# Sink values with one whole stationary square, the turn of x one step later, the first mask ahead of the query split

### What is the reference?

```python
scores = scale * np.matmul(q, k.transpose(0, 1, 3, 2))      # 2 x 8 heads, 768 x 768, head_dim 64
keep = (pos[None, :] < n_sink) | ((rel >= 0) & (rel < window))   # n_sink 4, window 128
scores = np.where(keep, scores, -1e9)
a = np.exp(scores - max); a = a / (a.sum(-1) + 1e-9)
x = (a @ v)                                     # to 2 x 768 x 512
h = np.maximum(x @ w_in, 0.0)                   # 1024 columns: u and v, 512 each
v_n = (v - mu) / np.sqrt(var + 1e-6)
v_s = np.einsum('ts,bsd->btd', w_spatial, v_n) + b_spatial[None, :, None]
x = (u * v_s) @ w_out
u = x + (np.maximum(x.T @ w_tok1, 0.0) @ w_tok2).T   # tokens, per batch
out = u + np.maximum(u @ w_ch1, 0.0) @ w_ch2         # channels, 1536 wide
```

### What was edited?

The two half products of a group's sink values become one product with the whole 128 x 128 square as weights. The turn of x goes one step later on all engines. The first queries' load moves from ScalarE's queue to SyncE's, behind the first keys; VectorE makes the first mask without the first half's query split in the middle, splits that half after it, and the second half after the first masked score. GpSimd's split of the first sink keys waits for the second masked score.

```diff
--- before.py
+++ after.py
@@ -65,7 +65,7 @@
 
 
 def x_turn_step(t):
-    return H * t + H - 1 + VALUE_LAG + 2
+    return H * t + H - 1 + VALUE_LAG + 3
 
 
 GENERAL_STEP = H
@@ -456,6 +456,7 @@
                         replace_x((g - 3) // 2)
 
             sp.dma_start(k_raw[:, 0, 0:256], kT[0, :, 0:256]).then_inc(s_first_k, 16)
+            sp.dma_start(q_raw[:, 0, 0:256], qT[0, :, 0:256]).then_inc(s_first_q, 16)
             sp.dma_start(k_raw[:, 0, 256:512], kT[0, :, 256:512]).then_inc(s_k[0], 16)
             sp.dma_start(q_raw[:, 0, 256:512], qT[0, :, 256:512]).then_inc(s_q[0], 16)
             load_qk(1)
@@ -543,6 +544,8 @@
                 pool.wait_ge(s_ks, 16 * (b + 1))
                 if b:
                     pool.wait_ge(scored, b * NT * H)
+                else:
+                    pool.wait_ge(masked_ready, 2)
                 pool.tensor_scalar(k_hi[:, :, P:P + SINKS], ks_raw[:, :, :], 1.0, 1.0, ALU.mult, ALU.mult).then_inc(ks_high_done, 1)
                 pool.wait_ge(ks_high_done, b + 1)
                 pool.tensor_tensor(k_lo[:, :, P:P + SINKS], ks_raw[:, :, :], k_hi[:, :, P:P + SINKS], ALU.subtract)\
@@ -704,7 +707,6 @@
                     ins.then_inc(g_pt_ready, 1)
 
             act.dma_start(par_i[:, :], params).then_inc(s_par, 16)
-            act.dma_start(q_raw[:, 0, 0:256], qT[0, :, 0:256]).then_inc(s_first_q, 16)
             for half in range(2):
                 k_first(half)
                 q_first(half)
@@ -790,7 +792,6 @@
                 done(dve.tensor_copy(par_f[:, 1:4:2], par_i[:, 1:4:2].bitcast(I32)))
                 done(dve.scalar_tensor_tensor(out=par, in0=par_f[:, 1:4:2], scalar=4294967296.0, in1=par_f[:, 0:4:2],
                                               op0=ALU.mult, op1=ALU.add))
-                q_first(0)
                 dve.tensor_scalar(sink_keep, key_sb, par[:, 0:1], None, ALU.is_lt)
                 done(dve.scalar_tensor_tensor(out=diag_keep, in0=rel_sb, scalar=par[:, 1:2], in1=diag_keep,
                                               op0=ALU.is_lt, op1=ALU.mult))
@@ -911,7 +912,7 @@
 
             dve.memset(ones[:, :].bitcast(F32), 1.0).then_inc(s_ones, 1)
             first_mask()
-            q_first(1)
+            q_first(0)
             for n in range(N_STEP + 4):
                 if n == GENERAL_STEP:
                     with dve.If(load_flag(dve) == 1):
@@ -932,6 +933,8 @@
                 for t in range(TILES):
                     if x_turn_step(t) == n - 1:
                         x_low(t)
+                if n == 0:
+                    q_first(1)
                 if n == 1:
                     q_low(1)
                 if n % 4 == 2 and 2 <= n // 4 + 1 < N_GROUP:
@@ -1093,10 +1096,8 @@
                     if g % 2 == 0 and t % NT == 2:
                         pe.wait_ge(s_vs, 16 * (t // NT + 1))
                     pe.wait_ge(pt_sink, sink_n[g] + 1)
-                    for half in (0, 1):
-                        rows = slice(64 * half, 64 * half + 64)
-                        ins = pe.matmul(bank[rows, 0:GV], p_ts[:, sink_n[g] % 2, rows],
-                                        vs_sl[:, GV * (g % 2):GV * (g % 2) + GV], start=False, stop=True, skip_group_check=True)
+                    ins = pe.matmul(bank[:, 0:GV], p_ts[:, sink_n[g] % 2, :], vs_sl[:, GV * (g % 2):GV * (g % 2) + GV],
+                                    start=False, stop=True, skip_group_check=True)
                 ins.then_inc(valued, 1)
 
             def first_quarters():
```

### What does the profiler show before the change?

The page is one execution under the profiler, slowest core; times in us unless marked ns, Lnnn a source line. Parts: engine busy times, 40 slices in busy tenths (PEclk is TensorE's granted clock), DMA queues, the critical chain, the costliest instruction groups (busy, mean ns, idle before and its releaser), DMA issues.

```text
span 498.8 us, 7945 instructions
## 1 busy us (share of the span) xinstructions
PE 482.5 (97%) x3054; PEld 414.5 (83%) x3054; DVE 210.0 (42%) x530; ACT 176.2 (35%) x367; POOL 156.4 (31%) x164
## 2 busy tenths in 40 slices
PE   5899999999999999999999999999999999999997
PEld 4777878888887999998888998888888888888885
DVE  6777776876675317653221332131131121311312
ACT  5888775776674331212441231001100100100110
POOL 4544552642342579505005069950000000000000
PEclk8699999999999999999999999999999999999999
DMA  6755324433201333201002023410020000200002
GB/s 189 248 172 152 106 89 116 130 121 94 85 24 49 95 102 107 68 1 57 23 1 85 0 85 104 129 42 0 1 85 1 0 1 0 85 0 0 1 0 84
DMA packets 19624, 34.08 MB, mean 68 GB/s; under 512 B 2304, under 2 KB 5376, under 8 KB 19584
## 3 DMA queue, kind: packets, MB, share of 16 engines
q1 hardware_dynamic: 19296, 33.42, 21.6%
q10 hardware_dynamic: 288, 0.13, 0.1%
HBM read 30.39 MB, written 3.15 MB: 67 GB/s over the span
## 4 chain that ended last, share of the span: by engine, by line
PE 93%; DVE 3%; issue 1%; DMA 1%; ACT 1%; DVEq 0%; ACTq 0%
PE bank L1013 25%; PE bank L1015 25%; PE bank L1014 25%; PE bank L1088 5%; PE bank L1052 4%; PE bank L1028 3%; PE bank L1029 2%; PE bank L1068 1%; PE bank L1098 1%; DVE p_t L838 1%; PE bank L1255 1%; DMA q_raw<-qT 1%; DVE masked L830 1%; DVE q_st L819 0%; ACT probs L649 0%
## 5 line engine op out<-in xcount | busy, mean ns | idle before, releaser
L1002 DVE SCALAR_TENSOR_TENSOR hch_lo<-bank,hch_hi 128x512 fp32r<-128x512 f32 x36 | 24.9, 691 | 153.8 <-ACT hch_hi L771 153.8
L771 ACT ACTIVATE hch_hi<-bank 128x512 fp32r<-128x512 f32 x36 | 21.5, 598 | 169.0 <-PE bank L1015 169.0
L649 ACT ACTIVATE probs<-masked,small 128x288 f32<-128x288 f32 (+1 forms) x96 | 48.9, 511 | 32.4 <-DVE small L830 30.8
L1015 PE MATMUL bank<-up_hi,wc_lo 128*128 128x512 f32 x144 | 56.0, 389 | 0.0
L1014 PE MATMUL bank<-up_lo,wc_hi 128*128 128x512 f32 x144 | 56.0, 389 | 0.0
L1013 PE MATMUL bank<-up_hi,wc_hi 128*128 128x512 f32 x144 | 56.0, 389 | 0.0
L1014 PE MATMUL bank<-hch_lo,wc_hi 128*128 128x512 f32 x144 | 56.0, 389 | 0.0
L1015 PE MATMUL bank<-hch_hi,wc_lo 128*128 128x512 f32 x144 | 56.0, 389 | 0.0
L1013 PE MATMUL bank<-hch_hi,wc_hi 128*128 128x512 f32 x144 | 56.0, 389 | 0.0
L830 DVE CUSTOM_DVE_ANT_0 masked<-bank,masks 128x288 f32<-128x288 f32 (+1 forms) x96 | 40.8, 426 | 26.4 <-PE bank L1029 24.0
L540 POOL TENSOR_TENSOR k_lo<-k_raw,k_hi 128x512 fp32r<-128x512 f32 x23 | 29.7, 1289 | 67.0 <-ACT k_hi L606 67.0
(11 more groups left out here) (128 smaller groups left out, 1018.2 us busy)
## 6 DMA issues: line engine op xcount, KB each, us to landing
stage<-w_c SPq DMA_DIRECT2D x24, 256.0 KB, 2.7
k_raw<-kT SPq DMA_DIRECT2D x23, 256.0 KB, 2.9
q_raw<-qT SPq DMA_DIRECT2D x23, 256.0 KB, 3.0
v_sl<-vL SPq DMA_DIRECT2D x12, 264.0 KB, 3.1
outT<-out_sb SPq DMA_DIRECT2D x11, 256.0 KB, 2.1
stage<-w_sp SPq DMA_DIRECT2D x12, 192.0 KB, 2.8
stage<-w_in SPq DMA_DIRECT2D x8, 256.0 KB, 3.9
stage<-w_out SPq DMA_DIRECT2D x4, 256.0 KB, 3.2
```

The costliest lines, as they stand in the source:

```text
L649: act.activation(probs[:, n % N_PROB, 0:w], masked[:, n % N_MASKED, 0:w], ACT.Exp, bias=least[:, n % 8:n % 8 + 1], scale=-1.0).then_inc(ex ...
L771: act.activation(hch_hi[:, u[2] % N_HCH, :], bank[:, :], ACT.Relu).then_inc(hi_ready, 1)
L1002: dve.scalar_tensor_tensor(out=hch_lo[:, f % N_HCH, :], in0=bank[:, :], scalar=0.0, in1=hch_hi[:, f % N_HCH, :], op0=ALU.max, op1=ALU.subt ...
L1015: return pe.matmul(out, a_lo, b_hi, start=False, stop=last, skip_group_check=skip)
```

### How long did it take before?

| what | value |
|---|---|
| time, median of 3 runs | 500.52 us (499.12 to 501.57) |
| the profiled execution | 500.64 us, span 498.8 us |
| TensorE matmul busy (PE) | 482.5 us, 97% |
| TensorE weight load busy (PEld) | 414.5 us, 83% |
| VectorE (DVE), ScalarE (ACT), GpSimd (POOL) busy | 210.0, 176.2, 156.4 us |
| granted clock, mean | 0.986 |
| share of the chain that ended last: PE | 93% |

### Did it help?

The kernel now needs 1.1% less time.

The changed kernel took 494.75 us (median of 6 runs, 494.23 to 495.57). The ratio to the kernel before is 0.9886, 95% interval 0.9872 to 0.9901, so it is faster by 1.1%, or 5.7 us of 500 (500.02 us is the median of the six executions of the kernel before that stand beside it). The forecast was 492.9 us with a range of 489.5 to 497.5. The profiled execution took 494.53 us with a span of 492.7 us. Its page shows TensorE busy for 481.7 us (98% of the span, 482.5 us before): little work went away, and idle time did.

What follows compares the result with a forecast made beforehand. From 21 us on TensorE was taken to set the time, so microseconds saved there should reach the end. Savings of 1.8 + 4.3 + 1.7 = 7.8 us gave 492.9 us, range 489.5 to 497.5 us.

Steps and rivals of the forecast that it cites:

- the start: First masks and scores: mask ahead of the query split, first score near 7 us, TensorE idle 2.77 to about 1; 1.8 us.
- the later turn of x: Attention part: x turned one step later no longer waits for VectorE to free a bank; 4.3 us of 5.4 us waits.
- the sinks: Sink value products of 16 groups: one square instead of four half passes, and less waiting at the next weight load; 1.7 us.
- a fifth for waits that come back: Turn of x: part of the 5.4 us of waits not counted as gain, since waits may reappear; leaves 4.3 us.
- the low part of x: After the turn of x: ready 2.0 us after the turn began, wanted two steps later, so it should be in time.
- the copy would be long done: Turn of x: one step later, VectorE's copy that frees the bank has long ended; part of the 4.3 us term.
- The forecast's way to a loss: Low part of x late in ten tiles by 0.7 us each, scores pushed, sink gain eaten: 501.5 us; 0.05 slower by over 0.5%.
- a square load would be exposed behind halved products: Sinks: the square's weight load, now exposed behind halved products, was subtracted within the 1.7 us term; no separate size given.

### Why the prediction held, and where its terms were wrong

The forecast was 7.8 us in three terms, 1.8 us from the start, 4.3 us from the later turn of x and 1.7 us from the sinks; 5.7 us were measured (494.75 us, ratio 0.9886 to the kernel before).

**The main cause: the later turn of x is worth about 5 us, nearly all of the gain.** With the turn alone put back the kernel took 499.74 us, ratio 0.9990, against 494.75 us and 0.9886; by the ratios that is 5.2 us, by the medians 5.0. TensorE then waited 5.2 us in eight turns again, against 1.1 us in two with the later turn. The turn of x of one tile stood right behind the odd pair's turn and the sink turn of the next tile. There are two turn banks, so it needed the bank of that pair, which VectorE was still copying out (0.69 us each time). TensorE stood still for 0.68 us at most of these turns, with the product quarters of the next step ready to run. One step later the copy runs beside those. That the bank is the reason, and not slack in general, was shown by moving only the eight turns that stood behind a sink turn: 494.97 us. With two of those eight left early (tiles 1 and 7) and two other tiles late in their place the kernel took 496.07 us, and the two waits, 0.77 and 0.68 us, were still there.

**The size of that term.** The forecast took 5.4 us of waits and left off a fifth for waits that come back. From the first group with sinks to the last the trace is 125.95 us long before and 121.13 us after, 4.8 us shorter, and 0.46 us are given back at the last tile, where TensorE waits for the low part of x. That makes 4.3 us there, the forecast's number, but not by its sum. It said that one step later the copy would be long done. In fact, in the tile looked at, the copy ended 0.06 us ahead of the turn, and in tiles 1 and 2, where the next scores but no product quarter stand beside it, 0.52 and 0.60 us of waiting stayed. In return each wait that went away was worth more than its length: between two turns of x in the middle of a batch it was 13.77 us with a wait of 0.68 us and is 12.98 us without, 0.79 us less. That 4.3 us came out again is in part luck. The rest of the 5 us lies in the first 35 us, where tiles 0 and 1 turn; there two executions of the same program differ by up to 1.3 us, and it was not separated from that.

**The low part of x came in time, as argued, with one exception.** The forecast's way to a loss was that it would be late in ten tiles by 0.7 us each. It was late once, by 0.46 us, in the last tile, where no scores and values stand between the turn and the product that needs it. With the last tile's turn left early that wait was gone.

**The sinks: 1.7 us forecast, nothing found.** This is the step that failed. I took the 0.54 us of the four half passes, set 0.44 us for the two whole ones against it, and added what the weight load behind them would no longer wait. What the half passes had above the columns, about 0.1 us, and the 0.1 us of exposed load behind them do not belong to the sinks. They belong to the passage from half weights to whole ones. Before, the passage stood between the halved sinks and the scores; now it stands between the halved values and the square. From the first value product to the second score product a group took 1.77 us before, 1.77 us after, and 1.77 us with the halves alone put back. With the same square moved between the two pairs, which adds one passage out of the halves and one back into them, it took 2.11 us and the kernel 500.56 us: the two extra passages cost 0.34 us per group and ate the whole gain of the change. The Trainium skill, page "TensorEngine Tiling (Array Packing)", section "Key Properties", states for a change of the tiling mode, as from half-width to whole weights: "Mode switching requires drain". These runs agree that a switch costs time, 0.34 us for the pair; that it is spent on a drain they do not show. The forecast said that a square load would be exposed behind halved products, but did not set that in full against the exposure counted as a gain, and so counted one passage as saved that was only moved.

**The start: 1.8 us forecast, about 0.5 us found, and not resolved from zero in the times.** The mechanism was right: mask ready near 6 us (5.90 measured), first score near 7 us (6.90), TensorE's idle time ahead of the scores that wait for masked ones down from 2.77 us to about 1 (0.62 and 0.45). The mask's last step also took 0.63 us instead of 1.17. But the sum stopped at the first scores. By the third masked score 1.0 us of the 2.2 was left, and by the ninth head's score 0.8 us (14.67 instead of 15.46 us). In the trace what comes between is the second group's queries: their load is issued 0.47 us later, since the first queries' load went ahead of it, they land near 7.6 us, and VectorE's split of them takes 1.05 us ahead of the third mask. This reading rests on the two traces; no run moved that load alone, nor GpSimd's new wait. With the turn of x back and the start changed the ratio was 0.9990 (0.9977 to 1.0003), and with the start alone put back 0.9895 against 0.9886. Both give some 0.5 us; by its median the second gives 1.1 us. The ninth head's first score product started between 14.62 and 15.21 us in the six traces with the new start and at 15.46 and 15.77 us in the two with the old, so the start does gain something there, 0.3 to 1.1 us. By the first group with sinks the two profiled executions make it look larger: its values begin at 34.07 us instead of 35.84, 1.8 us sooner. But TensorE's clock came back 3.3 us sooner in the one than in the other. With the same new start, the same late turn and the clock back only near 23 us (the kernel with the square between the pairs) they began at 35.34 us, 0.5 us sooner than before.

So about 5.2 us from the turn of x, nothing from the sinks and the 0.5 us that are left for the start make the 5.7 us. The total came near the forecast partly by luck: the largest term came out 0.9 us above its forecast, and the two small ones were each more than 1 us too large, so the errors partly cancelled.

### What carries over to other kernels?

When a piece of work waits for a buffer that was filled right before it, look for a step at which the copy out of that buffer has ended, or runs beside work that is ready. Moving the piece there costs nothing as long as its reader has time, and which buffer it waits for is read from the order of turns of all tiles, not from the tile's own number. Before a half-width product is merged into a whole one, count the passages between half and whole weights on the way through the whole group: a saving that only moves a passage is none, and an added pair of passages costs more than the merge could give. At the start of a kernel follow a gain past the first product to the next load that is waited for, and before two traces are compared there, compare the time of one and the same product in both.

### What was not expected of the hardware?

- The passage in and out of half-width weights: 0.34 us per pair of passages, over 16 groups 5.5 us by the traces and 5.7 us by the kernel's time, with no product and no column more.
- TensorE's clock in the first 23 us differs from execution to execution while the program up to there is the same, and the clock row does not always tell it. In the kernel before, the row is 0.50 (1.2 GHz) from 8 to about 21.6 us, in the changed kernel's profiled execution from 8 to about 18.3 us, and in the run with the sinks as halves again from about 8.5 to 18.8 us. In the other five traces it is 1.00 from the start. But the second score product of a head (288 columns) takes 0.44 us in the stretches at 0.50 and 0.29 us from 24 us on in every trace, and in these five, too, it takes 0.41 to 0.45 us until past 20 us. Their clock row is therefore not to be taken at its word before then. With the square between the pairs, in a stretch whose row says 1.00 and in the same step of the changed kernel:

```profile
9.20:21.00 11.80, 10.23 (x63) 8.11 (x62) 8.54 (x35) 8.55 (x23) 6.16 (x7) 1.00 0.75 247
20.92 0.45 PE L1032 MATMUL bank<-k_lo,q_st 128*128 128x288 f32 x1
```

```profile
19.84 0.29 PE L1032 MATMUL bank<-k_lo,q_st 128*128 128x288 f32 x1
```

- What that costs, as an estimate: three executions have the same program up to the first group with sinks. Where the clock was back by 18.3 and 18.8 us, the group's values started at 34.07 and 34.42 us; where these products stayed slow to about 23 us, at 35.34 us. Of the 1.3 us between the first and the last, 0.5 us were there at the ninth head already (14.67 against 15.21 us), where all three ran at the lower clock; the second lay 0.35 us behind the first at both places. So the later clock cost about 0.7 us, no less than the 0.5 us found for the start. What decides when the clock comes back these runs do not show.
